# An attention, expert and mixing kernel: earlier branch exit on VectorE, one-hot tables off Pool, another order of routing and list start

## The edit

VectorE leaves the branch after the last attention block. Its copies of x tiles come behind the branch, and tile 6 goes to ScalarE. The two tables that Pool multiplied are made by VectorE and ScalarE. VectorE makes the gate shares ahead of the step tables. `pick_last` and the reading of `tiles` stand ahead of the list and not between its loops. ScalarE splits piece 7 ahead of the store of y. TensorE gets other filler matmuls, and turns the first tile behind the wait for the step tables.

```diff
-        tok_place = part(NT)
+        tok_place = part(1)
...
-        def over_list(engine, tiles, list_tile, midway=None):
+        def over_list(engine, tiles, list_tile):
             with engine.Fori(0, NT) as t:
                 list_tile(t)
-            if midway is not None:
-                midway()
...
-        X_BY_DVE = (6, 8, 10)
+        X_BY_DVE = (8, 10)
...
 # Pool
-            nc.gpsimd.iota(tok_place, base=1, pattern=[[0, NT]], channel_multiplier=1,
+            nc.gpsimd.iota(tok_place, base=1, pattern=[[0, 1]], channel_multiplier=1,
...
-            pool.wait_ge(in_tile_set, 1)
-            nc.gpsimd.tensor_tensor(out=spread[:, 0, :, :], in0=in_tile, in1=per_tile(tok_first), op=ALU.mult).then_inc(spread_set, 1)
-            nc.gpsimd.tensor_tensor(out=spread[:, 1, :, :], in0=in_tile, in1=per_tile(tok_place), op=ALU.mult).then_inc(spread_set, 1)
...
 # ScalarE
+            act.wait_ge(in_tile_set, 1)
+            nc.scalar.activation(spread[:, 1, :, :], in_tile, ACT.Copy, scale=tok_place[:, 0:1]).then_inc(spread_set, 1)
             set_x_hi(0)
...
-                    split_some(4, 5, 6)
+                    split_some(4, 5, 6, 7)
                     act.wait_ge(y_done, t + 1)
                     act.wait_ge(y_stored, t * 16 + 32)
                     nc.scalar.activation(y_out, bank_c[:, 0, :], ACT.Copy, scale=gains[:, bass.ds(t, 1)]).then_inc(y_out_set, 1)
-                    split_some(7)
...
 # VectorE, end of the attention branch
                 window_pass()
-                set_xt()
             with dve.Else():
...
-                set_xt()
             linked[0] = base[0] + HP * 2 * BLOCKS
+            set_xt()
...
 # VectorE, routing
-            tt(in_tile, ..., ALU.is_equal).then_inc(in_tile_set, 1)
+            link(tt(in_tile, ..., ALU.is_equal))
+            nc.vector.sem_inc(in_tile_set, 1)
+            tt(spread[:, 0, :, :], in_tile, per_tile(tok_first), ALU.mult).then_inc(spread_set, 1)
             PICKS = NT // 3
             for j in range(0, NT, PICKS):
                 tt(pick[:, j:j + PICKS, :], ..., ALU.is_equal).then_inc(picks_set, PICKS)
-            link(nc.vector.tensor_copy(end_i[:, :], r_cum))
+            link(nc.vector.tensor_copy(tok_parts[:, 0, :], tok_p[:, :]))
+            link(tt(tok_rest[:, :], tok_p[:, :], tok_parts[:, 0, :], ALU.subtract))
+            link(nc.vector.tensor_copy(tok_parts[:, 1, :], tok_rest[:, :]))
+            link(tt(tok_rest[:, :], tok_rest[:, :], tok_parts[:, 1, :], ALU.subtract))
+            link(nc.vector.tensor_copy(tok_parts[:, 2, :], tok_rest[:, :]))
+            dve.wait_ge(map_done, 1)
+            nc.vector.tensor_copy(rows_i[:, 1:1 + MAPS], map_bank).then_inc(map_set, 1)
+            for w in range(3):
+                tt(spread[:, 2 + w, :, :], in_tile, per_tile(tok_parts[:, w, :]), ALU.mult).then_inc(shares_set, 1)
+            ahead(nc.vector.tensor_copy(end_i[:, :], r_cum))
             link(tt(r_step, ..., ALU.is_ge))
             link(nc.vector.reduce_sum(r_stepe, r_step, AX_X))
-            dve.wait_ge(map_done, 1)
-            nc.vector.tensor_copy(rows_i[:, 1:1 + MAPS], map_bank).then_inc(map_set, 1)
...
             nc.vector.sem_inc(steps_set, 1)
-            (the five tok_parts operations and the three of spread[:, 2 + w], as above)
             nc.vector.sem_inc(routing_done, 1)
...
             nc.vector.tensor_copy(gains[:, :], gain_bank).then_inc(gain_set, 1)
+            tiles = dve.value_load(end_i[0:1, E - 1:E], min_val=NT, max_val=STEPS)
+            nc.vector.tensor_copy(last_row[:, :], rows_i[:, bass.ds(tiles, 1)]).then_inc(last_row_set, 1)
+            dve.wait_ge(last_row_set, 1)
+            ts(last_pick[:, :], chunk_iota[:, :], last_row[:, 0:1], None, ALU.is_equal).then_inc(last_pick_set, 1)
             def list_tile(t):
...
-            tiles = dve.value_load(...)
-            def pick_last():
-                (the three lines on last_row and last_pick, as above)
-            over_list(dve, tiles, list_tile, pick_last)
+            over_list(dve, tiles, list_tile)
...
 # TensorE
-            keep_busy(12)
-            turn_tile(0)
+            keep_busy(5)
             pe.wait_ge(shares_set, 3)
             (36 matmuls into gain_bank)
             last.then_inc(gain_done, 1)
+            keep_busy(5)
             pe.wait_ge(steps_set, 1)
+            tiles = pe.value_load(end_i[0:1, E - 1:E], min_val=NT, max_val=STEPS)
+            turn_tile(0)
+            keep_busy(4)
             def list_tile(t):
...
-            tiles = pe.value_load(end_i[0:1, E - 1:E], min_val=NT, max_val=STEPS)
             over_list(pe, tiles, list_tile)
```

More of the change, by code:

```diff
@@ L685, in _ @@
             last.then_inc(iotas_done, 1)
-            def per_tile(a):
-                return a.rearrange("p (j o) -> p j o", o=1).to_broadcast([P, NT, MAPS])
-            pool.wait_ge(in_tile_set, 1)
-            nc.gpsimd.tensor_tensor(out=spread[:, 0, :, :], in0=in_tile, in1=per_tile(tok_first), op=ALU.mult).then_inc(spread_set, 1)
-            nc.gpsimd.tensor_tensor(out=spread[:, 1, :, :], in0=in_tile, in1=per_tile(tok_place), op=ALU.mult).then_inc(spread_set, 1)
             pool.wait_ge(x_stored, 16 * (BLOCKS + 1))
@@ L1214, in _, with per_tile @@
             link(nc.vector.tensor_copy(slot_at, slot_parts[:, :, :]))
-            tt(in_tile, t_iota.rearrange("p (o t) -> p o t", o=1).to_broadcast([P, NT, MAPS]),
-               slot_at[:, 1, :].rearrange("p (j o) -> p j o", o=1).to_broadcast([P, NT, MAPS]), ALU.is_equal).then_inc(in_tile_set, 1)
+            link(tt(in_tile, t_iota.rearrange("p (o t) -> p o t", o=1).to_broadcast([P, NT, MAPS]),
+                    slot_at[:, 1, :].rearrange("p (j o) -> p j o", o=1).to_broadcast([P, NT, MAPS]), ALU.is_equal))
+            nc.vector.sem_inc(in_tile_set, 1)
+            def per_tile(a):
+                return a.rearrange("p (j o) -> p j o", o=1).to_broadcast([P, NT, MAPS])
+            tt(spread[:, 0, :, :], in_tile, per_tile(tok_first), ALU.mult).then_inc(spread_set, 1)
             PICKS = NT // 3
@@ L1248, in _ @@
             nc.vector.sem_inc(steps_set, 1)
[L1250 to L1256, removed]
             nc.vector.sem_inc(routing_done, 1)
@@ L1305, in list_tile @@
                         tile(1)
-            tiles = dve.value_load(end_i[0:1, E - 1:E], min_val=NT, max_val=STEPS)
-            def pick_last():
-                nc.vector.tensor_copy(last_row[:, :], rows_i[:, bass.ds(tiles, 1)]).then_inc(last_row_set, 1)
-                dve.wait_ge(last_row_set, 1)
-                ts(last_pick[:, :], chunk_iota[:, :], last_row[:, 0:1], None, ALU.is_equal).then_inc(last_pick_set, 1)
-            over_list(dve, tiles, list_tile, pick_last)
+            over_list(dve, tiles, list_tile)
             def chunk_t(c):
```

## The computation

```python
def reference(...):
    x = attention(q, k, v, n_global, n_local)      # B=2, H=8, S=768, D=64: local window plus global keys
    x = x.transpose(0, 2, 1, 3).reshape(B, S, 512)
    x = moe(x, w_gate, w_local, w1, w2)
    return mix(x, mu_k, mu_r, w_k, w_v, w_r)

def moe(x, w_gate, w_local, w1, w2):               # 8 experts, F = 1024
    logits = x @ w_gate
    local_gate = sigmoid(x @ w_local)
    for each sequence b, for each token s in order:
        fresh_e = argmax(logits[b, s])
        e = fresh_e if s == 0 or local_gate[b, s] < 0.5 else prev_e
        prev_e = e
        p = softmax(logits[b, s])
        out[b, s] = p[e] * (relu(x[b, s] @ w1[e]) @ w2[e])

def mix(x, ...):
    x_prev = x shifted by one token
    xk, xr = mu_k*x + (1-mu_k)*x_prev, mu_r*x + (1-mu_r)*x_prev
    return sigmoid(xr @ w_r) * (relu(xk @ w_k)**2 @ w_v)
```

## Where the time went without the edit

| | before |
|---|---|
| time, median of 3 runs | 542.38 us (541.71 to 544.23) |
| the profiled execution | 542.48 us, its span 540.8 us |
| mean granted TensorE clock of it | 0.972 |
| TensorE busy | 512.7 us (95%) |
| VectorE busy | 333.0 us (62%) |
| ScalarE busy | 258.1 us (48%) |
| Pool busy | 140.8 us (26%) |
| chain that ended last | PE 87%, DVE 4%, issue 3%, DMA 2%, SPq 2%, ACT 1% |

### Profiler output for the unedited kernel

How to read it: one execution, slowest core, us unless ns; L and a number is a source line. 1 busy time by engine, 2 the same in 40 slices (tenths; PEclk the granted TensorE clock), 3 DMA queues, 4 the chain that set the end, 5 groups by cost and what they waited for, 6 DMA issues and landing times.

```text
span 540.8 us, 9119 instructions
## 1 busy us (share of the span) xinstructions
PE 512.7 (95%) x2898; PEld 432.9 (80%) x2899; DVE 333.0 (62%) x644; ACT 258.1 (48%) x546; POOL 140.8 (26%) x199
## 2 busy tenths in 40 slices
PE   8799999996679999999999899989999999999997
PEld 7588888884568888888888688759889989988985
DVE  3377777765838156547292883755469449539691
ACT  3476666653026254738274764557362352442410
POOL 7137001601222221212221221212243233324400
PEclk9799999998689999999999999997999999999999
DMA  9977646773018238375674895211002101200101
GB/s 167 252 170 191 153 100 161 245 264 120 1 60 284 105 95 308 123 269 182 206 243 165 279 311 227 67 70 61 0 1 74 42 0 31 85 0 1 61 0 58
DMA packets 71859, 70.72 MB, mean 131 GB/s; under 512 B 51008, under 2 KB 51024, under 8 KB 71824
## 3 DMA queue, kind: packets, MB, share of 16 engines
q1 hardware_dynamic: 66016, 54.80, 34.2%
q0 software_dynamic: 3824, 12.35, 6.5%
q10 hardware_dynamic: 1984, 3.15, 1.8%
HBM read 58.74 MB, written 11.54 MB: 130 GB/s over the span
## 4 chain that ended last, share of the span: by engine, by line
PE 87%; DVE 4%; issue 3%; DMA 2%; SPq 2%; ACT 1%; DVEq 0%; ACTq 0%; POOLq 0%
PE bank_a L1615 10%; PE bank_a L1617 9%; PE bank_a L1616 9%; PE bank_c L1615 7%; PE bank_c L1617 7%; PE bank_c L1616 7%; PE bank_b L1617 4%; PE bank_b L1616 4%; PE bank_b L1615 4%; PE bank_b L1467 4%; PE bank_c L1481 4%; PE bank_c L1480 3%; PE bank_b L1655 3%; PE bank_t L1457 3%; PE bank_t L1420 2%
## 5 line engine op out<-in xcount | busy, mean ns | idle before, releaser
L1263 DVE TENSOR_TENSOR w_lo<-mix_w,w_hi 128x1024 fp32r<-128x1024 f32 x64 | 75.3, 1218 | 1.5 <-ACT w_hi L862 1.5
L862 ACT ACTIVATE w_hi<-mix_w 128x1024 fp32r<-128x1024 f32 x64 | 65.0, 1056 | 11.9 <-issue 11.9
L782 ACT ACTIVATE region<-region,neg_max 128x256 f32<-128x256 f32 (+1 forms) x96 | 46.3, 483 | 33.6 <-DVE neg_max L1030 33.6
L1615 PE MATMUL bank_a<-w_hi,xe_hi 128*128 128x512 f32 x128 | 52.1, 407 | 2.1 <-issue 2.1
L1615 PE MATMUL bank_c<-w_hi,hid_hi 128*128 128x512 f32 x128 | 52.8, 412 | 0.0
L1054 DVE COPY region<-bank_b 128x512 f32<-128x512 f32 (+1 forms) x48 | 30.9, 645 | 32.7 <-PE bank_b L1467 30.9
L1617 PE MATMUL bank_a<-w_hi,xe_lo 128*128 128x512 f32 x128 | 50.7, 396 | 0.0
L1616 PE MATMUL bank_a<-w_lo,xe_hi 128*128 128x512 f32 x128 | 50.4, 394 | 0.0
L1617 PE MATMUL bank_c<-w_hi,hid_lo 128*128 128x512 f32 x128 | 50.1, 391 | 0.0
L1616 PE MATMUL bank_c<-w_lo,hid_hi 128*128 128x512 f32 x128 | 49.9, 390 | 0.0
L1615 PE MATMUL bank_a<-x_hi,w_hi 128*128 128x384 f32 x128 | 45.1, 352 | 2.6 <-DVE x_lo L1348 2.6
(11 more groups left out here) (296 smaller groups left out, 1217.6 us busy)
## 6 DMA issues: line engine op xcount, KB each, us to landing
mix_w<-in_moe_w SPq DMA_DIRECT2D x64, 512.0 KB, 5.7
region<-in_q SPq DMA_DIRECT2D x16, 192.0 KB, 3.6
region<-in_k SPq DMA_DIRECT2D x16, 192.0 KB, 4.3
region<-in_v SPq DMA_DIRECT2D x16, 192.0 KB, 2.9
x_rows<-x_tok POOLq DMA_DIRECT2D x4, 768.0 KB, 4.9
out<-region SPq DMA_DIRECT2D x12, 256.0 KB, 2.1
region<-y_tokens ACTq DMA_DIRECT2D x9, 256.0 KB, 2.8
mix_w<-in_moe_w_k SPq DMA_DIRECT2D x4, 512.0 KB, 4.6
```

Of the source, the lines that this page charges most:

```text
L782: nc.scalar.activation(src, src, ACT.Exp, bias=neg_max[:, c:c + 1], scale=-1.0, accum_out=row_sum[:, c:c + 1]).then_inc(probs_ready, 1)
L862: nc.scalar.activation(w_hi[s][:, piece(n)], raw[:, piece(n)], ACT.Copy).then_inc(w_hi_split, 1)
L1263: tt(w_lo[s][:, piece(n)], raw[:, piece(n)], w_hi[s][:, piece(n)], ALU.subtract).then_inc(w_split[n], 1)
L1615: mm(out, lhs[0], rhs[0], start=first, stop=False)
```

## A guess before measuring

TensorE was taken to bound the list, so gains come only in the serial stretch before it and at the seam. 0.8 + 0 - 0.4 + 0.7 + 0.7 = 1.8 us gained: 542.4 to 540.6 us, range 538.4 to 542.7.

## On the chip

New time over old: 0.9857, so faster.

The changed kernel took 535.99 us in the median of 4 runs (534.53 to 536.94), against 543.12 us (541.71 to 544.23, 4 runs) for the kernel before. The ratio is 0.9857, 95% interval 0.9834 to 0.988: 7.1 us less. The forecast was 540.6 us with a range from 538.4 to 542.7 us.

The account below looks back on a forecast made before the run.

Parts of the forecast that it names:

- The seam: Between the list's first two loops: taking out the pick and splitting piece 7 earlier gains 0.7 us; issue behind it stays.
- The list's entry: Tile 0's turn waits for step tables and register read, 0.4 us lost in the sum; 2.10 us of issue remain.
- The clock: Over the list's first 4.5 us, fillers may keep the clock up, regaining 1.7 us: 40% chance, 0.7 us on average.
- The branch exit: Before the list: VectorE leaving the branch two copies earlier hides most of 2.84 us of issue; 0.8 us gained.
- The tables: Before the list: VectorE's extra product costs 0.4 us, three picks run some 0.5 us faster without Pool; 0 in the sum.

## Afterwards

### Why the forecast missed

The direction was right and the size was not: 1.8 us were forecast and 7.1 us measured. The step that failed, in two places, was the same: the time in issue (the engine waits for nothing that the profile shows) of VectorE and TensorE at the start of a loop was taken as a cost that stays. It went, because other work now covers it.

**The main cause.** Two places make 5.1 of the 6.5 us between the two profiled executions, in nearly equal parts. First, TensorE's new order ahead of the list. From the end of the last map product (the products that make the list of row numbers) to the first turn of hidden values in the list it took 14.49 us before and 12.01 us after; with TensorE's old order put back alone it took 15.01 us again. The kernel then took 537.37 us, 1.4 us more, with an interval too wide to confirm that size. Second, the seam between the list's first two loops. TensorE's turn of the hidden values of the thirteenth tile waited 2.48 us for VectorE before and not at all after; with a memset of 0.06 us and a wait for it put there it waited 2.10 us again, and the kernel took 539.26 us.

**The seam: forecast 0.7 us, measured 2.63 us. This step failed.** The forecast subtracted the work of VectorE's choice of the last row (a copy, a wait for it and a compare, 0.6 us) and said that the issue time behind it stays. It went, from 2.19 to 0.22 us. In the changed kernel VectorE's program has nothing left to wait for in the twelfth tile once ScalarE has split the last piece of the weights (piece 7), at 301.75 us. The next loop's first operation ran at 304.69 us, 2.9 us later, and VectorE's four queued subtractions (299.85 to 304.47 us) covered that time. With the memset and its wait between the loops, the first operation came 2.6 us behind the end of what was waited for (303.95 to 306.53 us), and nothing covered it. With the choice moved ahead of the list but piece 7 still split late, VectorE's program was held until 305.2 us and the next loop's operation came at 308.40 us, 3.2 us later, of which one subtraction covered 1.2 us. So the two edits do not add: each alone leaves a late hold. Of the 2.48 us of wait, the early split alone took away 0.30 us and the moved choice alone 0.76 us. The Trainium skill says in "Runtime: NRT & Kernel Launch", section "Instruction fetch mechanics", that a taken branch whose target lies outside the window already loaded forces a fetch before execution can go on. Whether that is what fills the 2.6 to 3.2 us is open, and the traces do not bear it out. Their packets of the instruction queues name no engine. One packet of 8 KB began in that span before the change and in each of the two runs with a wait between the loops, but none between 301.75 and 304.69 us in the changed kernel, nor between 305.20 and 308.40 us with piece 7 split late.

**The list's entry: a loss of 0.4 us was forecast, and 0.9 us came as a gain. This step failed too.** The turn of the first tile does come later, by 0.73 us (5.74 us behind the last map product, 5.01 us before). The forecast had 0.3 to 0.6 us for that, by the wait for the step tables and the register read, and the turn did begin 0.78 us behind the end of the last operation on those tables (151.31 to 152.09 us). But the 2.10 us of issue ahead of the first product were said to remain. Before, TensorE's 36 small products for the gains and its register read lay between the turn and the loop, and 1.63 of the 2.10 us came when x was already split (153.35 to 154.98 us). In the new order the turn comes last, and what it takes to enter the loop runs beside ScalarE's and VectorE's splitting of x, which the product needs anyway. How much of this is the place of the products and how much that of the register read, no run tells apart. From the turn's start to the first product it was 3.65 us before and 2.06 us after.

**The clock: forecast 0.7 us on average, as a 40% chance of 1.7 us; measured 1.6 us.** From the first product to the first hidden turn it took 5.83 us before and 4.21 us after, with the granted clock of the first 4.5 us at 0.62 before and 1.00 after. The size of the loss was right, and that it went was not for the reason given: the fillers behind the turn were to keep the clock up, and with them taken out it stayed at 1.00 and the kernel took 535.58 us. TensorE's order did it, as far as one profiled execution of each kernel shows: the clock over the list's start was 1.00 in the changed kernel and in the five experiments that kept the new order, and fell in the two kernels with the old one. Before, TensorE's work ahead of a bare 2.10 us was small (1.57 us busy in 3.7 us), and the clock then fell to its lower level, 1.2 GHz. With the old order put back it fell to 0.50 behind 2.07 us of issue. In the new order without the last fillers it did not fall behind 1.41 us. Whether that gap, or the fillers ahead of it, decides was not told apart. The length of a gap does not decide alone: at the seam TensorE stood still for 2.48 us before and for 2.18 us with the choice of the last row put back, and the clock stayed at 1.00 both times; behind the 2.10 us with the memset it fell to 0.50, which cost another 1.6 us.

**The branch exit: forecast 0.8 us, measured 0.75 us.** VectorE leaves the attention branch two copies of x earlier, and its 2.84 us of issue are gone from ahead of the sums of the logits. With the exit put back alone it cost 0.68 us in the trace; the kernel took 536.99 us, which cannot be told from the changed kernel's 535.99 us. This step was right.

**The tables: forecast nothing, measured 0.5 us.** VectorE's three compares into `pick` fell from 2.72 to 1.89 us once Pool stood still beside them, 0.8 us and not the forecast 0.5 us; with Pool's two products put back they took 2.73 us. Against that stands VectorE's one more product, 0.42 us by the trace where 0.4 us were estimated. The Trainium skill says in "GPSIMD Engine Reference", section "Specifications", that Pool's SBUF interfaces are shared with VectorE, with contention for VectorE instructions with two SBUF inputs; these compares have two, and the trace agrees.

**What was not in the sum.** The early split of piece 7 also shortened the way from the thirteenth tile to the mixing layer: 51.2 us in the changed kernel and in four of the experiments, 51.77 us both before and with the late split put back. (The fifth, with the memset and its wait, had 52.86 us from the fallen clock.) A wait of 0.18 us at the next seam is part of it. The 0.34 us within the first loop and the 0.5 us in the mixing layer have no cause that a run shows.

### What to carry to other kernels

Read the time in issue at the start of a loop together with what the engine has queued when its program gets there. Here it cost nothing while queued work covered it, and 2.1 to 2.6 us when a wait just ahead of the loop had drained the engine, however small the work waited for. So put no wait for an engine's own operation, and no wait for another engine's late result, at the end of a loop body or between loops; and look for all such holds at once, since taking away one of two gains little. Ahead of a loop, let the last thing be the operation whose consumers on other engines cover the entry into the loop.

### What the runs showed of the hardware that was not expected

- A one-column memset of 0.06 us and a wait for it between two loops cost VectorE 2.58 us of issue and TensorE 2.10 us.
- Two late holds of VectorE ahead of the second loop (its choice of the last row, and the late split of piece 7) cost TensorE 2.48 us together, and 2.18 and 1.72 us alone.
- The granted clock stayed at 1.00 behind gaps of 2.48 and 2.18 us of TensorE at the seam, and fell to 0.50 for 3.3 us behind one of 2.10 us.
- Four filler matmuls behind the turn of the first tile changed neither the granted clock (1.00 with and without them) nor the distance from the turn to the start of the first product (2.06 us in both).
- VectorE's three compares into `pick`, with two inputs in SBUF, took 44% longer (2.72 us for 1.89 us) while Pool multiplied beside them.
